# Splitting expert weights in the order in which TensorE reads them, and the first expert's ahead of the routing

### Which function is being tuned?

```python
def _moe2_ref(x, w_gate, w_output_gate, w1, w2):     # x: 1792 x 768, 8 experts, F 1024
    logits = x @ w_gate
    e_idx = np.argmax(logits, axis=1)                # one expert for each token
    ...
    for e in range(E):
        mask = e_idx == e
        h = np.maximum(x[mask] @ w1[e], 0.0)         # w1[e]: 768 x 1024
        ye = h @ w2[e]                               # w2[e]: 1024 x 768
        out[mask] = gate_w[mask, None] * eom[mask, e, None] * ye
    return out

def reference(**kwargs):
    attn_out = _attn_ref(...)                        # 4 x 12 heads, 448 x 64
    x = attn_out.transpose(0, 2, 1, 3).reshape(1792, 768)
    x = _moe_ref(x, w_in, w_out)                     # squared ReLU, 768 -> 2048 -> 768
    return _moe2_ref(x, ...)
```

### What was edited?

In the last dense batch ACT and DVE now make the high parts of the first expert's w2 (from chunk 3 on) and ACT those of its w1 (from chunk 13 on), POOL and DVE the low parts; the loads of w2 come before those of w1. In the expert loop the pieces of the two projections are interleaved on ACT and DVE. POOL takes one w1 half and seven w2 pieces, DVE eleven w1 halves and the last w2 piece. Only ACT's and DVE's w2 pieces, and the later pieces of the second half of w1, still come behind the last tile of the expert before. In each tile ACT applies the ReLU of the first half before it scales the finished tile's output, and issues the load of rows two tiles ahead earlier; TensorE does three blocks of the second half instead of two before it turns the hidden rows. The first expert has its own copy of the tile loop.

```diff
 # SyncE, last dense batch
-                    if last and 1 <= c <= KD:
-                        load_w1(0, c - 1)
-                    elif last and KD < c <= KD + C2:
-                        load_w2(0, c - 1 - KD)
+                    if last and 1 <= c <= C2 // 2:
+                        load_w2(0, 2 * c - 2)
+                        load_w2(0, 2 * c - 1)
+                    elif last and C2 // 2 < c <= C2 // 2 + KD:
+                        load_w1(0, c - 1 - C2 // 2)
...
 # GpSimd
+            pool.wait_ge(up_done, C1 * B)
+            for c in range(HALF_C, POOL_C):
+                low_w2(0, c)
+            low_w1(0)
             wait_rows(B - 1)
             store_rows()
...
-                pool.wait_ge(tile_done, first + 1)
-                for c in range(C2):
-                    if c < HALF_C:
-                        pool.wait_ge(w2_high_act, HALF_C * e + c + 1)
-                    else:
-                        pool.wait_ge(w2_high_dve, HALF_C * e + c - HALF_C + 1)
-                    pool.tensor_tensor(w2_lo[c][:], w2_raw[c][:], w2_hi[c][:].bitcast(F32), ALU.subtract).then_inc(w2_low, 1)
+                low_w1(e)
+                for c in range(POOL_C):
+                    low_w2(e, c)
...
 # ScalarE, last dense batch: after chunk c
+            def first_expert(b, c):
+                if W2_AT <= c < W2_AT + HALF_C:
+                    high_w2(0, c - W2_AT)
+                if c >= W1_AT:
+                    act.wait_ge(w_in_low, C1 * b + c + 1)
+                    act.wait_ge(w_out_low, C1 * b + c + 1)
+                    for k in ((0, 1, 2), (3,), (4, 5))[c - W1_AT]:
+                        high_w1(0, 0, k)
+                        high_w1(0, 1, k)
...
 # ScalarE, each expert after the first
-                for half_done, at in ((up_a_done, 0), (up_b_done, HALF_F)):
-                    act.wait_ge(half_done, first + 1)
-                    for k in range(KD):
-                        ...
+                act.wait_ge(up_a_done, first + 1)
+                for k in range(KD):
+                    high_w1(e, 0, k)
+                act.wait_ge(up_b_done, first + 1)
+                high_w1(e, 1, 0)
+                high_w1(e, 1, 1)
                 act.wait_ge(tile_done, first + 1)
-                for c in range(HALF_C):
-                    act.wait_ge(w2_loaded[c], 16 * e + 16)
-                    act.copy(w2_hi[c][:], w2_raw[c][:]).then_inc(w2_high_act, 1)
+                high_w2(e, 0)
+                high_w1(e, 1, 2)
+                high_w1(e, 1, 3)
+                high_w2(e, 1)
+                high_w1(e, 1, 4)
+                high_w1(e, 1, 5)
+                high_w2(e, 2)
+                high_w2(e, 3)
...
 # ScalarE, a tile
-                    scale_half(n)
-
                     act.wait_ge(up_a_done, n + 2)
                     act.activation(h[:, 0:HALF_F], banks[:, UP_A, 0:HALF_F], ACT.Relu).then_inc(h_a_set, 1)
+                    scale_half(n)
                     ...
                     read_turned_rows(n + 1)
+                    load_rows(n + 2)
                     act.wait_ge(h_b_turned, n + 1)
                     act.copy(h_hi[:, HALF_C:C2]...).then_inc(h_b_high, 1)
-                    load_rows(n + 2)
...
 # VectorE, end of the last dense batch, ahead of read_acc(B - 1)
+                    dve.wait_ge(up_done, C1 * B)
+                    for half in range(2):
+                        for k in range(KD // 2):
+                            low_w1(0, half, k)
+                    low_w2(0)
...
 # VectorE, ahead of read_logits(B - 1)
+            for half in range(2):
+                for k in range(KD // 2, KD):
+                    if (half, k) != POOL_PIECE:
+                        low_w1(0, half, k)
...
 # VectorE, each expert after the first
+                for k in range(KD - 1):
+                    low_w1(e, 0, k)
+                low_w1(e, 1, 0)
+                low_w1(e, 1, 1)
                 dve.wait_ge(tile_done, first + 1)
-                for c in range(HALF_C, C2):
-                    ...
+                high_w2(e, 4)
+                low_w1(e, 1, 2)
+                low_w1(e, 1, 3)
+                high_w2(e, 5)
+                low_w1(e, 1, 4)
+                low_w1(e, 1, 5)
+                high_w2(e, 6)
+                high_w2(e, 7)
+                low_w2(e)
...
 # TensorE, a tile
-                    up_block(e, 0, 1)
-                    up_block(e, 1, 1)
+                for k in range(KD // 2):
+                    up_block(e, k, 1)
                 pe.wait_ge(h_a_set, n + 1)
                 turn_hidden(H_A, 0).then_inc(h_a_turned, 1)
-                    for k in range(2, KD):
+                for k in range(KD // 2, KD):
                     mm = up_block(e, k, 1)
```

More of the change, by code:

```diff
@@ L138, in attention_moe_kernel @@
         w1_high = sem("w1_high")
-        w1_low = sem("w1_low")
+        w1_low_dve = sem("w1_low_dve")
+        w1_low_pool = sem("w1_low_pool")
         w2_high_act = sem("w2_high_act")
         w2_high_dve = sem("w2_high_dve")
-        w2_low = sem("w2_low")
+        w2_low_pool = sem("w2_low_pool")
+        w2_low_dve = sem("w2_low_dve")
         row_loaded = sem("row_loaded")
@@ L291, in attention_moe_kernel @@
         at[0] = x_tail
-        w2_lo = [lsb(f"w2_lo{c}", [P, DM], F32R) for c in range(6)]
+        w2_lo = {c: lsb(f"w2_lo{c}", [P, DM], F32R) for c in (0, 1, 4, 5, 6, 7)}
         assert at[0] <= layer_base - PAIRS * S * 4
         at[0] = xlo_tail
-        w2_lo += [lsb(f"w2_lo{c}", [P, DM], F32R) for c in range(6, C2)]
+        for c in (2, 3):
+            w2_lo[c] = lsb(f"w2_lo{c}", [P, DM], F32R)
+        assert at[0] <= layer_base - PAIRS * S * 4 + (B - 1) * KD * S * 4
         h = lsb("h", [P, F2])
@@ L314, in attention_moe_kernel @@
         RANK_BANK = 6
+        W1_PIECES = [(half, k) for half in range(2) for k in range(KD)]
+        POOL_PIECE = (0, KD - 1)
+        DVE_PIECES = [p for p in W1_PIECES if p != POOL_PIECE]
+        POOL_C = C2 - 1
+        W2_AT, W1_AT = 3, C1 - 3
         LOGITS_AT, PIECES_AT, RANKS_AT, STORE_AT = 0, 2, 2 + 2 * TB, 4 + 2 * TB
@@ L373, in tiles_of @@
         def tiles_of(eng, e):
-            first = eng.value_load(first_tile[0:1, ds(e, 1)], min_val=0, max_val=TILES - 1)
-            end = eng.value_load(end_tile[0:1, ds(e, 1)], min_val=1, max_val=TILES)
+            if isinstance(e, int) and e == 0:
+                return 0, eng.value_load(end_tile[0:1, 0:1], min_val=1, max_val=TILES)
+            first = eng.value_load(first_tile[0:1, ds(e, 1)], min_val=1, max_val=TILES - 1)
+            end = eng.value_load(end_tile[0:1, ds(e, 1)], min_val=2, max_val=TILES)
             return first, end
@@ L473, in _ @@
             sp.dma_start(xrow[:], sorted_rows[0:BT]).then_inc(row_loaded, 16)
+            sp.wait_ge(w1_low_dve, len(DVE_PIECES))
             with sp.Fori(0, E - 1) as e:
                 for k in range(KD):
-                    sp.wait_ge(w1_low, 2 * KD * e + KD + k + 1)
+                    sp.wait_ge(w1_low_dve, len(DVE_PIECES) * e + DVE_PIECES.index((1, k)) + 1)
+                    if k == KD - 1:
+                        sp.wait_ge(w1_low_pool, len(DVE_PIECES) * e + len(DVE_PIECES))
                     load_w1(e + 1, k)
                 for c in range(C2):
-                    sp.wait_ge(w2_low, C2 * e + c + 1)
+                    if c < POOL_C:
+                        sp.wait_ge(w2_low_pool, POOL_C * e + c + 1)
+                    else:
+                        sp.wait_ge(w2_low_dve, e + 1)
                     load_w2(e + 1, c)
@@ L580, in store_rows, with low_w1, low_w2 @@
                                             in_=x2rows[:, j], in_offset=None).then_inc(stored[j % 2], 16)
+            def low_w1(e):
+                half, k = POOL_PIECE
+                cols = slice(half * HALF_F, half * HALF_F + HALF_F)
+                if isinstance(e, int):
+                    pool.wait_ge(w1_high, 2 * KD)
+                    pool.wait_ge(down_done, C1 * B)
+                else:
+                    pool.wait_ge(w1_high, 2 * KD * e + W1_PIECES.index(POOL_PIECE) + 1)
+                pool.tensor_tensor(w1_lo[k][:, cols], w1_raw[k][:, cols], w1_hi[k][:, cols].bitcast(F32),
+                                   ALU.subtract).then_inc(w1_low_pool, len(DVE_PIECES))
+            def low_w2(e, c):
+                if c < HALF_C:
+                    pool.wait_ge(w2_high_act, HALF_C * e + c + 1)
+                else:
+                    pool.wait_ge(w2_high_dve, HALF_C * e + c - HALF_C + 1)
+                pool.tensor_tensor(w2_lo[c][:], w2_raw[c][:], w2_hi[c][:].bitcast(F32), ALU.subtract).then_inc(w2_low_pool, 1)
             def dense_batch(b, post, more):
                 for c in range(C1):
+                    if not more and W2_AT < c <= W2_AT + HALF_C:
+                        low_w2(0, c - W2_AT - 1)
                     if post and c == STORE_AT:
@@ L610, in _ @@
             pool.wait_ge(table_set, 4)
-            with pool.Fori(0, E) as e:
```

(160 more changed lines are left out.)

### What did one profiled run look like?

One profiled execution on the slowest core, in us unless ns is written; L12 is line 12 of the kernel. 1 busy time (PEld: TensorE's weight loads), 2 busy tenths in 40 slices (PEclk: granted clock), 3 DMA queues, 4 the chain that ended last, 5 costly groups with the idle time before them and its releaser, 6 DMA issues.

```text
span 1192.8 us, 17668 instructions
## 1 busy us (share of the span) xinstructions
PE 1122.8 (94%) x5480; PEld 940.1 (79%) x5481; DVE 646.7 (54%) x1025; ACT 607.4 (51%) x991; POOL 511.1 (43%) x374
## 2 busy tenths in 40 slices
PE   4999999999999999999999999993999969999997
PEld 3666666666799999999999999993788857988786
DVE  6888888888355546454645542324441584242441
ACT  5888888887444435544444424322451534242451
POOL 6444555453445324453444422231642476014642
PEclk9999999999999999999999999997899989999999
DMA  2243222223233323325233434512653577125611
GB/s 71 62 125 85 57 58 58 58 58 106 91 107 122 112 80 107 106 82 177 79 106 106 152 133 171 189 56 74 225 188 115 186 275 248 52 92 199 237 40 53
DMA packets 118695, 140.14 MB, mean 117 GB/s; under 512 B 30739, under 2 KB 90643, under 8 KB 118656
## 3 DMA queue, kind: packets, MB, share of 16 engines
q1 hardware_dynamic: 113264, 120.81, 31.3%
q0 software_dynamic: 2800, 11.71, 2.6%
q10 hardware_dynamic: 2592, 7.12, 1.8%
HBM read 124.74 MB, written 16.17 MB: 118 GB/s over the span
## 4 chain that ended last, share of the span: by engine, by line
PE 78%; POOL 8%; DVE 5%; issue 3%; ACT 2%; ACTq 1%; DMA 1%; SPq 0%; POOLq 0%; DVEq 0%
PE banks L1217 12%; POOL w_lo L619 7%; PE banks L1313 7%; PE banks L1320 7%; PE banks L1317 7%; PE banks L1254 7%; PE banks L1256 7%; PE banks L1255 7%; PE banks L1378 5%; PE banks L1179 3%; PE banks L1202 3%; PE banks L1203 3%; ACT w_hi L831 2%; PE banks L1365 2%; PE banks L1367 2%
## 5 line engine op out<-in xcount | busy, mean ns | idle before, releaser
L551 POOL TENSOR_TENSOR wout_lo<-w_raw,wout_hi 128x768 fp32r<-128x768 f32 x64 | 119.2, 1863 | 269.1 <-ACT wout_hi L722 262.9
L619 POOL TENSOR_TENSOR w_lo<-w_raw,w_hi 128x768 fp32r<-128x768 f32 x64 | 135.8, 2155 | 118.0 <-ACT w_hi L835 115.7
L1217 PE MATMUL banks<-prob,v_ones 112*128 112x448 f32 x384 | 167.9, 541 | 0.7 <-ACT even_raw L669 0.7
L938 DVE TENSOR_TENSOR g_raw<-g_raw 128x448 f32<-128x448 f32 x64 | 53.7, 839 | 167.9 <-ACT g_raw L732 167.9
L1313 PE MATMUL banks<-g_hi,wout_lo 128*128 128x448 f32 x384 | 144.0, 375 | 0.0
L1254 PE MATMUL banks<-xhi,win_lo 128*128 128x448 f32 (+1 forms) x384 | 141.0, 367 | 1.1 <-DVE logits L981 1.1
L1317 PE MATMUL banks<-g_lo,wout_hi 128*128 128x448 f32 x384 | 141.9, 369 | 0.0
L1320 PE MATMUL banks<-g_hi,wout_hi 128*128 128x448 f32 x384 | 141.8, 369 | 0.0
L1255 PE MATMUL banks<-xlo,win_hi 128*128 128x448 f32 (+1 forms) x384 | 140.4, 366 | 0.0
L1256 PE MATMUL banks<-xhi,win_hi 128*128 128x448 f32 (+1 forms) x384 | 140.3, 365 | 0.0
L510 POOL TENSOR_TENSOR rrms<-msq,neg_half 112x8 f32<-112x8 f32 x48 | 78.6, 1638 | 127.4 <-DVE msq L872 127.2
(11 more groups left out here) (169 smaller groups left out, 2312.7 us busy)
## 6 DMA issues: line engine op xcount, KB each, us to landing
w_raw<-in_moe_w_in_dram SPq DMA_DIRECT2D x64, 384.0 KB, 4.0
w_raw<-in_moe_w_out_dram SPq DMA_DIRECT2D x64, 384.0 KB, 4.5
w_raw<-in_moe_w_dram SPq DMA_DIRECT2D x48, 512.0 KB, 5.9
w_raw<-in_moe_w_dram SPq DMA_DIRECT2D x64, 384.0 KB, 4.5
xrow<-sorted_rows ACTq DMA_DIRECT2D x18, 386.0 KB, 3.1
qk_raw<-in_q_dram SPq DMA_DIRECT2D x48, 112.0 KB, 2.3
qk_raw<-in_k_dram SPq DMA_DIRECT2D x48, 112.0 KB, 2.2
v_ones<-in_v_dram SPq DMA_DIRECT2D x48, 112.0 KB, 2.5
```

The costliest lines, as they stand in the source:

```text
L551: pool.tensor_tensor(wout_lo[c % 2][:], w_raw[c % RAW][:, 1], wout_hi[c % 2][:].bitcast(F32), ALU.subtract).then_inc(w_out_low, 1)
L619: pool.tensor_tensor(w2_lo[c][:], w2_raw[c][:], w2_hi[c][:].bitcast(F32), ALU.subtract).then_inc(w2_low, 1)
L1217: mm = pe.matmul(weigh, v_ones[r][:, t], prob[m % 3][:, t], start=(t == 0), stop=(t == TB - 1))
```

### How fast was the old version?

| what | value |
|---|---|
| median of three runs | 1196.67 us (1195.88 to 1197.43) |
| the profiled execution | 1194.48 us, its span 1192.8 us |
| TensorE (PE) busy | 1122.8 us, 94% of the span |
| DVE, ACT, POOL busy | 54%, 51%, 43% |
| low part of a w1 half (DVE) | x96, 68.3 us busy |
| low part of a w2 piece (POOL) | x64, 135.8 us busy, mean 2155 ns |
| granted TensorE clock, mean | 0.986 |

### What was expected?

TensorE was taken to bound the expert layer, standing only at changes of expert. Gains of 14 us (ordinary changes), 3 us (one-tile change) and 3.5 us (first expert), less 0.5 us spill, gave 20 us: 1176.5 us, range 1168 to 1187 us.

### What happened to the run time?

New time over old: 1.0438, so slower.

The kernel became slower: 1248.65 us in place of 1196.28 us (medians of four runs each), a ratio of 1.0438, 95% interval 1.042 to 1.0457. The profiled execution has a span of 1247.0 us, 54.2 us more than before.

The account below looks back on a forecast made before the run.

Parts of the forecast that it names:

- the 2.9 us: Expert loop, 880 to 900 us, around an ordinary change of expert: TensorE busy for 17.12 us, so 2.9 us lost.
- six ordinary changes: Changes of expert except that around 960 to 980 us: about 2.3 of 2.9 us back at each, 14 us.
- the two waits named: TensorE at changes of expert: hidden rows wait for ACT's ReLU, 9.0 us; down projection for POOL's low parts, 8.8 us.
- The slower side: DVE and POOL slow each other: copy and logits some 8 us late, each change 1 us worse; 1210 us, chance 0.04.
- DVE's seven new pieces: End of the dense layer: DVE's new work, about 5 us, falls in 4.93 us idle ahead of its copy, rest behind.
- 0.5 us for spill: End of the dense layer: 0.5 us taken off the gain for DVE's new work running over its idle time.
- The first expert's splits leave the path: Between turned rows and first product: about 2.4 us, and most of 1.6 us lost in 840 to 860 us; 3.5 us.
- The change behind the expert with one tile: Change around 960 to 980 us: loses 6.8 us, part of it the arrival of weights; 3 us expected back.
- The sum, 20 us: Whole kernel: 14 + 3 + 3.5 - 0.5 = 20 us gained, so 1176.5 us.

### Why was the prediction wrong?

**The main cause.** DVE's splits of expert weights read two SBUF operands or cast from SBUF to SBUF, and such an operation doesn't run beside a GpSimd subtraction: one of the two waits until the other has ended, and in the changed kernel DVE is nearly always the one that waits. The change starts GpSimd on w2 while DVE still has w1 pieces and casts to make, so those take 2.2 us in place of 0.55 to 0.69 us, TensorE waits for them, and its clock falls. The number that shows it: with GpSimd made to wait, so that it begins w2 only when DVE's w1 pieces and casts are made, and nothing else altered, the kernel took 1190.02 us in place of 1248.65 us. DVE's operations that read PSUM and SBUF aren't held up: all 34 low parts of hidden rows take 0.67 to 0.69 us, in the kernel before and in the changed one, also beside a running subtraction. In the kernel before, where DVE was ahead:

```profile
881.52 9.75 POOL L619 TENSOR_TENSOR w_lo<-w_raw,w_hi 128x768 fp32r<-128x768 f32 x4 [16.57 <-ACT w_hi L835]
882.23 1.96 DVE L1143 CAST w_hi<-w_raw 128x768 fp32r<-128x768 f32 x4
885.96 0.69 DVE L1148 TENSOR_TENSOR h_lo<-banks,h_hi 128x512 fp32r<-128x512 f32 x1 [1.19 <-ACT h_hi L842]
```

The Trainium skill, "SBUF — State Buffer", section "Who interferes with whom", says: "A DVE instruction with two SBUF inputs contends with a GpSimd instruction that reads SBUF", and that the shared port pair is held for a whole instruction, so that the other fully blocks. The traces agree: 2.2 us beside a GpSimd instruction of 1.84 us, 1.4 us beside one of 1.00 us. Its remark that the order of issue decides who blocks agrees in part: the same four casts took 1.96 us when DVE was ahead and 8.42 us, with the old order put back on ACT and DVE, when GpSimd was. But in the first case GpSimd's subtraction wasn't let in when the DVE operation under way had ended; it lasted 4.34 us, through a low part and four casts.

**Step by step.**

- *The change starts GpSimd 2 to 3 us earlier, and about 2.3 of the 2.9 us come back at each of six ordinary changes (all but the one around 960 to 980 us), 14 us.* This is the step that failed. It added durations from the trace as if DVE and GpSimd ran side by side. GpSimd did start earlier (its first w2 piece for the second expert begins 15.0 us behind ACT's ReLU in the second tile, 17.9 us before), and the two waits named (for the ReLU and for GpSimd's low parts) did vanish. But the first ordinary change, taken as the two tiles around it, went from 40.9 to 49.0 us where two undisturbed tiles take 36.4 us: a cost of 4.5 us became one of 12.6 us. The sign was in the profile before: the low parts on GpSimd have a mean of 2155 ns, with 1.84 us as their median and 4.37 us as the longest, and DVE's low parts of w1 a mean of 786 ns with a longest of 2347 ns. Where equal instructions differ that much, the long ones here held a wait inside them.
- *The slower side: the two engines slow each other, 8 us in the routing and 1 us more at each change, 1210 us.* The mechanism was named, given a chance of 0.04, and its term for the changes was mis-sized. In the routing the logits were read 8.1 us later, as said, but the copy only 4.2 us; the rest is TensorE's longer products, and the kernel lost 6.6 us by it. At an ordinary change it was not 1 us but 8.1 us more (12.6 less 4.5): late pieces of 2.2 us each add up one behind another, and the lower clock comes on top. Over all changes TensorE stood still for 21.7 us more and took 29.7 us longer for the same matmuls.
- *DVE's seven new pieces fall in 4.93 us of idle time ahead of its copy; 0.5 us for spill.* As durations this was right: with GpSimd's pieces moved behind the routing table they fitted, with 0.45 us left. With GpSimd beside them they took 7.3 us, the squares and low parts ahead of them 3.3 in place of 1.3 us, the copy came 4.2 us late, and the kernel lost 6.6 us.
- *The first expert's splits leave the path: 2.4 us and most of 1.6 us.* Right. The first product starts 0.06 us behind the last low part of the turned rows (2.4 us before), and the first two tiles are 18.2 us apart in place of 19.9 us.
- *The change behind the expert with one tile: part of its 6.8 us is the arrival of weights, 3 us back.* Three changes follow on one another there, around two experts with one tile each (DVE's splits begin at 933.6, 953.5 and 985.6 us before). In the changed kernel the middle one gave nothing (30.6 us from one ReLU of the first half to the next, 30.2 us before). With GpSimd held back it took 23.1 us, but the tiles on either side took 1.1 and 1.4 us longer, so 4.6 us came back over the three. At this place the kernel before already shows the blocking that the change brought to all the others: twelve low parts of w1 took 17.16 us beside GpSimd, 7.31 us at the first change, and all of TensorE's 7.9 us of waits for DVE from 870 us on fall between 942 and 1016 us. With GpSimd held back these waits are gone. What the arrival of weights costs was not isolated.

```profile
874.99 7.31 DVE L1138 TENSOR_TENSOR w_lo<-w_raw,w_hi 128x512 fp32r<-128x512 f32 x12 [2.29 <-ACT w_hi L831]
953.54 17.16 DVE L1138 TENSOR_TENSOR w_lo<-w_raw,w_hi 128x512 fp32r<-128x512 f32 x12 [2.28 <-ACT w_hi L831]
960.06 8.89 POOL L619 TENSOR_TENSOR w_lo<-w_raw,w_hi 128x768 fp32r<-128x768 f32 x4 [0.49 <-ACT w_hi L835]
```

- *The sum, 20 us.* With both overlaps taken away the kernel took 1183.67 us, 12.9 us less than before. In the two profiled executions, 10.9 us apart, 4.5 us of that lie ahead of the second tile's ReLU, where 3 us were forecast, and 6.4 us in the seven changes, where 17 us were. So the forecast of the ordinary changes was too high even without the blocking: held back, GpSimd becomes the last again (TensorE waits 15.7 us for it, in 32 places), the first change gives back 1.0 us, not 2.3 us, and the four changes away from the experts with one tile 1.1 us together.

**What it was not.** Not the interleaving: it is in the kernel of 1190.02 us as it is in that of 1248.65 us, and with the old order put back alone the kernel stayed at 1250.21 us, since then DVE's casts and the hidden rows' low part were held up (72.6 us of waits). Not the new order in a tile (the ReLU ahead of the scaling, three blocks in place of two): that too is in the kernel of 1190.02 us. Not bandwidth: with each GpSimd subtraction cut in two the kernel took 1225.82 us, and DVE's slow operations took 1.4 us, not 2.2 us. In the old order the turning point was one small piece: with the w1 half of 1.7 us given back from GpSimd to DVE it took 1192.17 us. In the changed kernel's own order that piece wasn't moved by itself.

### What carries over to other kernels?

Work that is moved to an idle GpSimd isn't free for DVE: where DVE subtracts or casts from SBUF to SBUF beside GpSimd, their instructions can queue behind one another, and here one of 0.6 us took 2.2 us beside GpSimd's of 1.84 us. Before making GpSimd start earlier, look at what DVE does in that stretch and which of its results TensorE wants first, and let GpSimd wait for DVE's last urgent piece; if they must overlap, make GpSimd's instructions short. And compare the mean and the longest of equal instructions with their median: where they are well above, look for the place, since the durations can't simply be added up in a new order.

### What did the runs show that was not expected?

- Who is blocked isn't decided by the start alone. In the kernel before, GpSimd's first subtraction begins at 881.52 us, and DVE makes one low part and four casts after that without delay, while the subtraction lasts 4.34 us. In the kernel with the old order put back it begins at 882.38 us, beside the same kind of DVE stream, and DVE's next low part at once takes 2.34 us. What settles this between requests 0.1 to 0.2 us apart stays open.
- TensorE's clock in the logit products fell without a longer wait ahead of them: 48 products took 5.19 us before, and 7.22 us in the kernel with GpSimd's pieces behind the routing table, each behind 0.7 us of waiting, at granted clocks of 0.90 and 0.72 in 806 to 812 us. No run isolated why.
- In the changes of expert the longer matmuls cost nearly as much as the waits: of 58.4 us between the second and the last ReLU that holding GpSimd back took away, 31.0 us were idle time and 27.3 us longer matmuls, at a granted clock of 0.87 against 1.00.
